# Strassen's scheme for the second batch's expert down products, from split weights kept in DRAM

## The edit

For the first batch, each expert's split weights are also written to DRAM: the seven up slots of each quad as they are (high and low), and for the down weights the raw quarters and four sums of quarters that GpSimd makes, split by ScalarE and VectorE. For the second batch nothing is split any more: the weights come back from DRAM, 1.75 MiB per up quad and 1 MiB for each of the seven down products of an expert.

The second batch's hidden values are multiplied by the token's mix weight as they leave PSUM, brought to the seven combinations by GpSimd (`mix_hidden`), split into high and low, and multiplied in 14 groups (seven products, two halves) of four tiles by three matmuls of 384 tokens. VectorE adds each group to one of 14 totals over all experts. After the last expert the totals are joined, and TensorE transposes them in 24 pieces into rows for the stores. In these steps the last quad's P4 stands ahead of all groups. The down stage of the first batch keeps its order of matmuls. The SBUF slab grows from 207 to 222 KiB.

```diff
+        FAST = blocks.index((1, HALVES))
+        FAST_QUAD = FP * FAST
+        FIRST_KEPT = FP * GATE
+        FIRST_TILE = FT * GATE
+        PAIRS_KEPT = (FAST - GATE) * FT // 2
+        ORDER = ("P1", "P5", "P3", "P7", "P6", "P2", "P4")
+        O11, T1, O22, T3, T2, O21, T4 = range(7)
+        GROUPS = 14
+        LOWS = 13
...
+                def save_up(quad):
+                    sp.dma_start(up_kept[quad - FIRST_KEPT], up_hl[quad % UP_BUFS][:].rearrange("p c s k f -> p (c s k f)").bitcast(F32)).then_inc(up_saved[quad % UP_BUFS], 16)
+
+                def save_pair(s, p):
+                    e, buf = s - GATE, 2 * p % DOWN_BUFS
+                    sp.wait_ge(down_ready, s * FT + 2 * p + 2)
+                    sp.dma_start(down_kept[e, :, p, :, 0:2 * P], down_hl[:, :, buf, 0:2 * P].bitcast(F32)).then_inc(pair_saved[p % 2], 16)
+                    sp.dma_start(down_kept[e, :, p, :, 2 * P:6 * P], down_hl[:, :, buf + 1, :].bitcast(F32)).then_inc(pair_saved[p % 2], 16)
+
+                def save_sums(s, p):
+                    sp.wait_ge(dsum_ready, FT // 2 * (s - GATE) + p + 1)
+                    sp.dma_start(down_kept[s - GATE, :, p, :, 6 * P:14 * P], dsum_hl[:].rearrange("p c s d -> p c (s d)").bitcast(F32)).then_inc(dsum_saved, 16)
...
+                def load_fast_up(quad):
                     if quad < QUADS:
-                        sp.wait_ge(up_ready, len(PIECES) * (quad - RAWS + 1))
-                        load_up(quad)
-
-                def next_down(tile):
-                    if tile < STEPS * FT:
-                        sp.wait_ge(down_ready, tile - RAWS + 1)
-                        load_down(tile)
-
-                for s in range(STEPS):
+                        source = quad - FAST_QUAD + FIRST_KEPT
+                        sp.wait_ge(product, made[quad - UP_BUFS, "P4"])
+                        if quad - UP_BUFS < FAST_QUAD:
+                            sp.wait_ge(up_saved[quad % UP_BUFS], saved_up(quad - UP_BUFS))
+                        sp.wait_ge(up_saved[source % UP_BUFS], saved_up(source))
+                        sp.dma_start(up_hl[quad % UP_BUFS][:].rearrange("p c s k f -> p (c s k f)").bitcast(F32), up_kept[quad - FAST_QUAD]).then_inc(fast_up_in[quad % UP_BUFS], 16)
...
+                def load_fast_w(m):
+                    e, k = divmod(m, 7)
+                    if e < E:
+                        if m < 3:
+                            sp.wait_ge(up_ready, len(PIECES) * FAST_QUAD)
+                            sp.wait_ge(down_ready, FT * FAST)
+                            sp.wait_ge(down_summed, 4 * PAIRS_KEPT)
+                            sp.wait_ge(dsum_ready, PAIRS_KEPT)
+                        else:
+                            sp.wait_ge(group_done, 2 * (m - 2))
+                        for n in range(2):
+                            sp.wait_ge(pair_saved[n], 32 * (2 * e + 2))
+                        sp.wait_ge(dsum_saved, 16 * (FT // 2 * e + 4) if m != 2 else 16 * PAIRS_KEPT)
+                        slot = RECIPE[ORDER[k]][0]
+                        sp.dma_start(fast_w[m % 3][:].rearrange("p f c d -> p (f c) d").bitcast(F32), down_kept[e, :, :, :, slot * 2 * P:(slot + 1) * 2 * P]
+                                     .rearrange("p f c d -> p (f c) d")).then_inc(fast_w_in[m % 3], 16)
+
...
+                for s in range(FAST, STEPS):
+                    e, quad = s - FAST, s * FP
+                    load_share(e + 1)
+                    for i in range(FP):
+                        load_fast_up(quad + UP_BUFS + i)
+                    for k in range(7):
+                        load_fast_w(7 * e + 3 + k)
...
+                def sum_down(s, p):
+                    tile, pair = s * FT + 2 * p, FT // 2 * (s - GATE) + p
+                    even, odd = down_raw[:, 0, :], down_raw[:, 1, :]
+                    s4, s1, s2, s3 = [dsum[:, n, :] for n in range(4)]
+                    pool.wait_ge(down_in[0], 16 * (tile // RAWS) + 16)
+                    pool.wait_ge(down_in[1], 16 * (tile // RAWS) + 16)
+                    pool.wait_ge(dsum_ready, pair)
+                    nc.gpsimd.tensor_tensor(s1, even[:, 2 * P:DM], odd[:, 2 * P:DM], ALU.add).then_inc(down_summed, 1)
+                    nc.gpsimd.tensor_tensor(s3, even[:, 0:2 * P], even[:, 2 * P:DM], ALU.subtract).then_inc(down_summed, 1)
+                    pool.wait_ge(down_summed, 4 * pair + 2)
+                    nc.gpsimd.tensor_tensor(s2, s1, even[:, 0:2 * P], ALU.subtract).then_inc(down_summed, 1)
+                    pool.wait_ge(down_summed, 4 * pair + 3)
+                    nc.gpsimd.tensor_tensor(s4, odd[:, 0:2 * P], s2, ALU.subtract).then_inc(down_summed, 1)
...
+                def mix_hidden(n):
+                    i = n % FP
+                    x = [hid_g[:, k, i, :] for k in range(7)]
+                    x12 = parts[:, C12, :]
+                    pool.wait_ge(scaled, 4 * n + 2)
+                    nc.gpsimd.tensor_tensor(x[T1], x12, x[O11], ALU.subtract).then_inc(mixed, 1)
+                    pool.wait_ge(scaled, 4 * n + 3)
+                    pool.wait_ge(mixed, 4 * n + 1)
+                    nc.gpsimd.tensor_tensor(x[T2], x[O22], x[T1], ALU.subtract).then_inc(mixed, 1)
+                    nc.gpsimd.tensor_tensor(x[T3], x[O22], x12, ALU.subtract).then_inc(mixed, 1)
+                    pool.wait_ge(scaled, 4 * n + 4)
+                    pool.wait_ge(mixed, 4 * n + 2)
+                    nc.gpsimd.tensor_tensor(x[T4], x[O21], x[T2], ALU.subtract).then_inc(mixed, 1)
...
+                def group(s, n, tiles):
+                    e, quad3 = s - FAST, s * FP + FP - 1
+                    k, half = divmod(n, 2)
+                    m = 7 * e + k
+                    ps, w = fast_bank(n), fast_w[m % 3]
+                    for f in tiles:
+                        if f == 0:
+                            pe.wait_ge(fast_w_in[m % 3], 16 * (m // 3 + 1))
+                            if n >= 4:
+                                pe.wait_ge(taken, GROUPS * e + n - 3)
+                            elif n == 0 and e == 0:
+                                pe.wait_ge(mix_copied, 1)
+                            elif n == 0:
+                                pe.wait_ge(taken, GROUPS * e - 1)
+                            elif n == 1:
+                                pe.wait_ge(scaled, 4 * (quad3 - FAST_QUAD) + 1)
+                            elif n == 2:
+                                pe.wait_ge(summed, 2 * quad3 + 1)
+                            else:
+                                pe.wait_ge(summed, 2 * quad3 + 2)
+                        pe.wait_ge(fast_ready, LOWS * e + (2 * f + k + 1 if k < 2 else 7 + k))
+                        x = (fast_h[:, k % 4, f, :], fast_l[:, k, f, :])
+                        for a, b in ((0, 0), (0, 1), (1, 0)):
+                            mm = nc.tensor.matmul(ps[:, 0:HALF], w[:, f, a, half * P:half * P + P], x[b],
+                                                  start=(f == 0 and a == b), stop=(f == FT // 2 - 1 and a == 1))
+                    if f == FT // 2 - 1:
+                        mm.then_inc(group_done, 1)
+
+                def fast_down(s):
+                    every, last = range(FT // 2), s == STEPS - 1
+                    p4(s * FP + FP - 1)
+                    group(s, 0, every)
+                    group(s, 1, every)
+                    for n in range(2, GROUPS):
+                        group(s, n, every)
+                        if n == GROUPS - 3 and not last:
+                            p1(s + 1, 0)
+                        if n == GROUPS - 2 and not last:
+                            p5(s + 1, 0)
+                        if n == GROUPS - 2 and last:
+                            pe.wait_ge(joined, 1)
+                            for t in range(QB // 2):
+                                turn_rows((a_ps[0], c_ps[0], b_ps[0])[t], ((O22, 0), (O22, 1), (T1, 0), (T1, 1)), t)
+
+                def turn_rows(ps, sources, t):
+                    for c, (k, half) in enumerate(sources):
+                        mm = nc.tensor.transpose(ps[:, c * P:c * P + P], totals[:, k, half, t * P:t * P + P], ident[:])
+                    mm.then_inc(rows_turned, 1)
...
                 def split_up(quad, piece):
-                    if quad >= QUADS:
+                    if quad >= FAST_QUAD:
                         return
                     lo, hi = PIECES[piece]
+                    if quad - UP_BUFS >= FIRST_KEPT:
+                        act.wait_ge(up_saved[quad % UP_BUFS], saved_up(quad - UP_BUFS))
                     act.wait_ge(up_in[quad % RAWS], 16 * (quad // RAWS) + 16)
                     if quad >= UP_BUFS:
                         act.wait_ge(product, made[quad - UP_BUFS, "P4"])
...
+                def high(e, k, i):
+                    n = FP * e + (FP - 1 if i is None else i)
+                    act.wait_ge(*((scaled, 4 * n + 1), (mixed, 4 * n + 1), (scaled, 4 * n + 3), (mixed, 4 * n + 3),
```

(119 more changed lines are left out.)

269 lines of the change are left out of this document (237 added, 32 removed).

## What the kernel has to compute

```python
def moe(x, w_in, w_out):                    # x: 1536 x 512, w_in: 512 x 2048
    h = x @ w_in
    return (h / (1 + np.exp(-h))) @ w_out

def moe2(x, w_gate, w1, w2):                # E = 8, w1: 8 x 512 x 1024, w2: 8 x 1024 x 512
    mix = balanced(np.exp(x @ w_gate))      # 8 rounds that even out rows and columns, 1536 x 8
    for e in range(E):
        out += mix[:, e:e + 1] * (np.maximum(x @ w1[e], 0.0) @ w2[e])
```

## The kernel as it stood

| | |
|---|---|
| time, median of three | 1337.34 us |
| span of the profiled execution | 1335.0 us |
| PE busy | 1324.9 us, 99% |
| DVE busy | 796.0 us, 60% |
| ACT busy | 610.1 us, 46% |
| POOL busy | 324.8 us, 24% |
| chain that ended last | PE 98%: L674 (up) 43%, L737 (down, experts) 39%, L734 (down, dense) 10% |
| DMA | 106.72 MB, mean 80 GB/s |

### One profiled run, no edit

The page is one execution under the profiler, slowest core; times in us unless marked ns, Lnnn a source line. Parts: engine busy times, 40 slices in busy tenths (PEclk is TensorE's granted clock), DMA queues, the critical chain, the costliest instruction groups (busy, mean ns, idle before and its releaser), DMA issues.

```text
span 1335.0 us, 21848 instructions
## 1 busy us (share of the span) xinstructions
PE 1324.9 (99%) x7902; PEld 1219.3 (91%) x7902; DVE 796.0 (60%) x1463; ACT 610.1 (46%) x1300; POOL 324.8 (24%) x370
## 2 busy tenths in 40 slices
PE   8999999999999999999999999999999999999998
PEld 7899999999889898999989898989899998989896
DVE  8877587577676464646455457646464645545452
ACT  7974454354526262525344354526252534435250
POOL 6654031405030213213030404030321304040200
PEclk9999999999999999999999999999999999999999
DMA  9723122212121222212131313222221212131211
GB/s 329 242 92 112 33 72 72 79 48 80 48 80 48 80 70 72 80 56 80 55 95 32 95 48 93 82 82 69 72 79 57 80 54 95 32 95 48 63 33 64
DMA packets 53018, 106.72 MB, mean 80 GB/s; under 512 B 5808, under 2 KB 15024, under 8 KB 52912
## 3 DMA queue, kind: packets, MB, share of 16 engines
q1 hardware_dynamic: 52912, 105.29, 25.4%
HBM read 102.12 MB, written 3.15 MB: 79 GB/s over the span
## 4 chain that ended last, share of the span: by engine, by line
PE 98%; DVE 1%; DMA 0%; issue 0%; POOL 0%; ACT 0%; SPq 0%; DVEq 0%; ACTq 0%; POOLq 0%
PE bank L674 43%; PE bank L737 39%; PE bank L734 10%; PE bank L593 2%; PE bank L576 2%; PE bank L560 1%; PE bank L602 0%; DMA k_sb<-kw 0%; PE bank L764 0%; POOL bias L468 0%; DVE prob L1225 0%; PE bank L787 0%; ACT hid_h L997 0%; DVE hid_l L1375 0%; PE bank L663 0%
## 5 line engine op out<-in xcount | busy, mean ns | idle before, releaser
L674 PE MATMUL bank<-xc_h,up_h 128*128 128x384 f32 x1120 | 375.6, 335 | 0.1
L674 PE MATMUL bank<-xc_h,up_l 128*128 128x384 f32 x1120 | 375.0, 335 | 0.0
L674 PE MATMUL bank<-xc_l,up_h 128*128 128x384 f32 x1120 | 374.8, 335 | 0.0
L737 PE MATMUL bank<-down_h,hid_l 128*128 128x512 f32 x768 | 299.7, 390 | 0.0
L737 PE MATMUL bank<-down_l,hid_h 128*128 128x512 f32 x768 | 299.6, 390 | 0.0
L737 PE MATMUL bank<-down_h,hid_h 128*128 128x512 f32 x768 | 299.4, 390 | 0.0
L484 POOL TENSOR_TENSOR up_raw<-up_raw 128x256 f32<-128x256 f32 x80 | 69.3, 866 | 892.4 <-DMA up_raw<-w_up 757.4
L1333 DVE TENSOR_TENSOR up_l<-up_raw,up_h 128x512 fp32r<-128x512 f32 (+1 forms) x234 | 202.8, 899 | 53.1 <-ACT up_h L930 52.0
L674 PEld LDWEIGHTS bank<-xc_h,up_h 128*128 128x128 f32 x1120 | 210.3, 188 | 4.2 <-issue 1.0
L674 PEld LDWEIGHTS bank<-xc_l,up_h 128*128 128x128 f32 x1120 | 210.2, 188 | 2.7
L674 PEld LDWEIGHTS bank<-xc_h,up_l 128*128 128x128 f32 x1120 | 210.3, 188 | 0.0
(11 more groups left out here) (130 smaller groups left out, 1445.7 us busy)
## 6 DMA issues: line engine op xcount, KB each, us to landing
up_raw<-w_up SPq DMA_DIRECT2D x80, 512.0 KB, 3.6
down_raw<-w_down SPq DMA_DIRECT2D x160, 256.0 KB, 2.7
v_sb<-vw SPq DMA_DIRECT2D x44, 256.0 KB, 4.7
k_sb<-kw SPq DMA_DIRECT2D x12, 288.0 KB, 7.1
q_sb<-qT SPq DMA_DIRECT2D x12, 256.0 KB, 5.7
out<-x_sb SPq DMA_DIRECT2D x11, 256.0 KB, 2.7
out<-x_sb SPq DMA_DIRECT2D x2, 128.0 KB, 2.8
nraw<-sizes SPq DMA_DIRECT2D x1, 2.0 KB, 2.8
```

Of the source, the lines that this page charges most:

```text
L674: mm = nc.tensor.matmul(ps[:, 0:HALF], a[quad % UP_BUFS][:, w, k, :], b[x][:, k, :], start=(n == 0 and not add), stop=(n == 5), skip_group ...
L737: mm = nc.tensor.matmul(ps[:], x[a][:, t // 3, t % 3 * P:t % 3 * P + P], w[b], start=start, stop=stop)
```

## A guess before measuring

TensorE, busy 99% of the span, was taken to bound the kernel. The terms summed as 1337.3 - 28 + 6 + 2.5 + 2 = 1320 us; the forecast was 1319 us, 8 in 10 between 1311 and 1335.

## On the chip

The edit cost 1.8% of the run time.

The changed kernel takes 1361.87 us, the median of four runs (1360.02 to 1364.11), against 1337.32 us: 1.0185 times the time before, 95% interval 1.0170 to 1.0199. It is 24.5 us slower, and outside the forecast range.

What follows compares the result with a forecast made beforehand.

Steps and rivals of the forecast that it cites:

- 2 us for queueing on DMA: Whole kernel: ScalarE waits for saves before it reuses buffers, so 2 us were added for queueing.
- The 28 us saved by fewer columns: Second-batch down stage: 168 matmuls of 384 columns replace 144 of 512, 29.1 against 32.6 us; eight experts save 28 us.
- The 6 us given back in front of the fourth product: Second-batch steps: TensorE waits for P7's end, ScalarE's 0.47 us copy and signals, about 0.75 us a step, 6 us in all.
- The 2.5 us at the end: End of the kernel: it grows by 24 transposes, copies and stores, about 2.5 us by estimate.
- VectorE and GpSimd fit: Per group pair, VectorE 3.6 of 4.15 us at most; per quad, VectorE 4.7 and GpSimd 6.1 of 7.3 us.
- a mean of 305 GB/s against 301 GB/s: First-batch expert: 4.2 MB in, 14.7 MB out in about 62 us, 305 GB/s; the busy opening's mean was 301, its peak higher.
- the strongest way to a slower kernel: First batch: saves at only 270 GB/s, eight experts at 70 us instead of 62, kernel about 1380 us; chance of slower 0.11.

## Review

### Why the prediction was wrong

The forecast was 1319 us, 1311 to 1335, with 0.86 on faster. The kernel took 1361.87 us in place of 1337.32. The step that failed is the term of 2 us for queueing on DMA; the work that was added to the gate step stood in no term at all.

**The main cause.** The transfers to and from DRAM share one queue, issued in order by one engine, and engines wait for some of them. Where the first batch ends they stand in an order that makes TensorE wait: 9.1 us for adds stuck behind a save of weight sums, 2.1 us behind a mix share (one expert's mix weights, broadcast to all partitions) and 10.0 us for the weights of the first fast step's fourth quad. With the clock at half speed after the two longer stops, the last step of the first batch took 73.18 us in place of 61.97, and the first fast one 71.68 us, where a fast one takes 59.42 us. The second half of the cause is the volume of the saves, which made the steps ahead of the last one in the first batch (5 to 10) longer too. The runs that show it: with only the loads around the handover reordered the kernel took 1351.9 us; with the saves of seven of eight experts cut to one partition of 128, 1346.1 us; with both, 1337.4 us. With the reordered queue and no later mix shares it took 1342.6 us. With all of that, and the gate step's added sums cut short, it took 1324.65 us, faster than before. That last kernel leaves out work that the result needs, so it shows where the time went and is not a kernel to use.

**The 28 us saved by fewer columns: nearly right.** The prediction priced 144 matmuls of 512 columns at 32.6 us and 168 of 384 columns at 29.1 us. A settled fast step, which is one expert of the second batch with the new down product, took 59.42 us against 61.97, 2.55 us less, and with its 0.55 us wait added back 3.1 us less, or 25 us over eight experts. What takes the other 0.4 us of a step was not looked into.

**The 6 us given back in front of the fourth product: right mechanism, slightly too large.** The last quad's fourth Strassen product now stands ahead of the down groups and needs a bank that ScalarE has copied. The wait for ScalarE's copy was 0.55 us each time, 4.4 us in all, not 0.75 and 6. With that product put behind the first group the wait turned into one of 0.65 us on the mean for VectorE's low part, and the fast steps stayed as long (60.09 against 59.96 us), so the one other place that was tried gives nothing back.

**The 2.5 us at the end: about right.** From the start of the last matmul of the groups to the end of the span it is 6.5 us (1354.10 to 1360.6) against 5.3 us (1329.74 to 1335.0), and the first 12 transposes stand in front of the last group for 1.2 us: 2.4 us.

**VectorE and GpSimd fit: right for the second batch, and not asked for the gate step.** (The gate step is the first expert step of the first batch, which also holds the eight rounds that even out the mix.) The prediction counted VectorE's work per pair of groups and per fast quad, and there no settled step waited for it. GpSimd's four sums of a quad took 4.6 us (1.02, 1.26, 1.02 and 1.34), less than the 6.1 us that were reckoned. But the split of the weight sums was added to the first batch too, and in the gate step VectorE was nearly full with the eight mix rounds. That step went from 68.69 to 74.56 us, and cutting the saves alone left it at 73.78 us, so 0.8 of the 5.9 us are DMA. With the high and low parts there cut to two columns as well it took 70.36 us, so some 3.6 us are that work on ScalarE and VectorE. Of the rest, 1.7 us, no run says what it is; GpSimd's sums were left in.

**2 us for queueing on DMA: the step that failed.** The prediction set a mean of 305 GB/s against 301 GB/s seen in the first 20 us of the kernel before, and took spare room above as nearly enough. Its reason was misread, as that opening was nearly idle for 3 us and not for a third of its 20, but room there was: the rest of the opening moved about 356 GB/s, and the changed kernel up to 449 GB/s. In the six experts' steps behind the gate step it moved 300 GB/s with its DMA engines busy for 78% of the time, and still lost 7.7 us, since ScalarE waited for single saves to land. What the mean hid is that the queue stood at 0 GB/s just before the handover, while SyncE waited for GpSimd, then had two loads of 1.75 MiB in front of a save that ScalarE waited for. The losses were 7.7 us in steps 5 to 10, which are six experts of the first batch (0.1 us with the saves cut to one partition), 11.2 us in the last step of the first batch, about 15 us in the first fast one (71.68 us, where 59.42 less the 2.8 us of groups that count to the next step is 56.6), and 3 us in later fast steps (59.96 us on the mean against 59.42): 37 us in place of 2. With the queue reordered, the saves cut, the later shares left out and the gate step's sums short these stretches keep 3.2 of the 37 us, so DMA had the other 34. Of the 3.2, 2.0 us are in the later fast steps, where only part of the loss is shown to be DMA's. With the 5.9 us of the gate step that is 43 us lost against about 18 us gained, 8 times 2.55 less 2.4, or 25 us, which is what was measured. What the prediction held to be the strongest way to a slower kernel doubted the saves' mean rate, with 270 GB/s and each first-batch expert at 70 us; steps 5 to 10 moved 300 GB/s and took 63.25 us. The mean rate was the wrong thing to doubt, and the order of the queue was not doubted at all.

The Trainium skill, in "DMA: Bandwidth & Descriptors", section "Queues, rings and completion order", says that each DMA engine takes descriptors in the order of its ring. The changed kernel agrees: the save of sums issued at 839.20 us, behind the 1.75 MiB load of 835.14 us, landed at 853.6 us, after that load (849.1 us) and 14.4 us after its issue, where the median of its kind is 8.8 us.

Open stays why the steps with full saves differ between kernels that are alike there: steps 5 to 11 took 452.7 us in the changed kernel and 459.7 us in the one that only moved the fourth product. The kernel before was measured again beside every experiment (1336.97 and 1337.38 us), but the changed kernel was not, so that the difference may lie with the occasion or the chip as well as with the kernel. No kernel was tried that keeps the shares whole and loads them in larger pieces.

### What to carry to other kernels

When weights are traded for DMA traffic, a mean rate below the peak settles little: list the transfers in the order of the one queue that carries them, mark the ones that an engine waits for, and ask what stands in front of each at the change of stages, where saves, loads and stores meet. Follow every engine that waits for a save to the work queued behind that wait: here an add that empties a bank waited for a copy that waited for a save. And price added work in the fullest step of an engine, not in the usual one.

### What the runs showed of the hardware that was not expected

A load broadcast from DRAM to 128 partitions in pieces of 512 bytes, 192 KB of it, landed in 9.2 us at the median, where 1 MiB in pieces of 1 KB took 5.8 us; around such a pair the core's whole DMA rate fell from 444 GB/s to between 165 and 239 GB/s, and leaving out the later ones brought 9.3 us. Whether the size of the pieces or the repeated source is at fault was not tried.

Loads and saves together moved up to 449 GB/s in a stretch of 3 us, more than the kernel before reached in any half microsecond of its opening, 404 GB/s.

After a stop of 10.0 us TensorE ran on at 0.50 of its clock, and 13 of its matmuls of 384 columns started 0.32 us apart in place of 0.17 us. That stop cost about 2 us more than its own length, by estimate from these distances.

One GpSimd sum of 128x256 values took 5.99 us where the median of its line is 0.96 us, at the same place, in the middle of the last step of the first batch, in all seven kernels with this code. VectorE ran a row of operations of 0.95 us on 128x768 values meanwhile, but no run was made to show that this is the cause.
